# The gate of a routed layer: from a column of the tokens' rows in memory to a scale at the last eviction

## What was changed

The gate's column leaves `x_tokens`, and with it the two stores of gates and the multiplication of each gathered block. The gates stay in SBUF in token order; the second half of them is computed behind `ids`. In the last MLP VectorE copies the four gate columns of a group of 512 tokens to `gate_c` in the middle of the 16 steps, and the four evictions scale by them. Besides, a semaphore `out_done` is raised for each of the first three output banks, so that banks 0 to 2 are evicted as each is finished, not all four at the group's end. And in the expert stage GpSimd copies the list for a block's scatter (`ids_of_block`) before two pieces of the weight split, where it did so behind them.

```diff
-        x_tokens = nc.dram_tensor("x_tokens", [N + P, DM + 1], F32, kind="Internal").ap()
+        x_tokens = nc.dram_tensor("x_tokens", [N + P, DM], F32, kind="Internal").ap()
-        x_blk = sb("x_blk", [P, DM + 1], F32)
+        x_blk = sb("x_blk", [P, DM], F32)
+        gate = sb("gate", [P, B * QT], F32)
+        gate_c = sb("gate_c", [P, TB // P], F32)
...
-            store_gate(0)
...
-            store_gate(1)
...
             pool.wait_ge(x_stored, 16 * (B * H // 2) + DMA_AHEAD)
-            pool.wait_ge(gate_stored, 16 * B)
...
-            def scatter_block(k):
+            def ids_of_block(k):
                 pool.wait_ge(y_stored, k * 16 + DMA_AHEAD)
                 pool.tensor_tensor(dcopy[:, :], zero_i[:, :], zero_i[:, :], ALU.add)
                 pool.drain()
                 pool.tensor_copy(dcopy[:, :], ids[:, bass.ds(k, 1)])
+
+            def scatter_block(k):
                 pool.wait_ge(yev_done, k + 2)
...
                         gather_block(k + 2)
+                        ids_of_block(k)
                         next_weights((9, 13))
                         scatter_block(k)
...
-                act.wait_ge(o_done, tb * CF2 + CF2 + AHEAD)
                 act.wait_ge(stored, tb * 64 + DMA_AHEAD)
+                act.wait_ge(gates_here, tb + 1)
                 for t in (0, 2):
-                    act.activation(o_sb[:, t, :], out_ps[t][:, :], ACT.Copy).then_inc(o_act, 1)
+                    act.wait_ge(out_done, tb * 3 + t + 1)
+                    act.activation(o_sb[:, t, :], out_ps[t][:, :], ACT.Copy, scale=gate_c[:, t:t + 1]).then_inc(o_act, 1)
...
-                pe.wait_ge(gated, k + 1)
+                pe.wait_ge(gathered, k * 16 + 16)
...
+                    if f == CF2 - 1 and t < TB // P - 1:
+                        mm.then_inc(out_done, 1)
...
             slots(1, range(QT))
-            gates(1)
             table(6)
...
             dve.tensor_copy(ids[:, :], ids_f[:, :]).then_inc(ids_done, 1)
+            gates(1)
...
-            def gate_x(k):
-
-                dve.wait_ge(gathered, k * 16 + 16)
-                dve.tensor_scalar(x_blk[:, 0:DM], x_blk[:, 0:DM], x_blk[:, DM:DM + 1], None, ALU.mult).then_inc(gated, 1)
-
-            gate_x(0)
             x_low(0)
...
+                    if f == CF2 // 2:
+                        dve.wait_ge(o_act, tb * 2 + AHEAD)
+                        dve.tensor_copy(gate_c[:, :], gate[:, bass.ds(tb * (TB // P), TB // P)]).then_inc(gates_here, 1)
...
+                dve.wait_ge(stored, tb * 64 + DMA_AHEAD)
+                dve.wait_ge(gates_here, tb + 1)
+                dve.wait_ge(out_done, tb * 3 + 2)
+                dve.tensor_scalar(o_sb[:, 1, :], out_ps[1][:, :], gate_c[:, 1:2], None, ALU.mult).then_inc(o_dve, 1)
                 dve.wait_ge(o_done, tb * CF2 + CF2 + AHEAD)
-                dve.wait_ge(stored, tb * 64 + DMA_AHEAD)
-                for t in (1, 3):
-                    dve.tensor_copy(o_sb[:, t, :], out_ps[t][:, :]).then_inc(o_dve, 1)
+                dve.tensor_scalar(o_sb[:, 3, :], out_ps[3][:, :], gate_c[:, 3:4], None, ALU.mult).then_inc(o_dve, 1)
```

More of the change, by code:

```diff
@@ L112, in attn_moe_mlp @@
         ez = s1("ez", [P, QT, E], F32)
-        gate = s1("gate", [P, B * QT], F32)
         prio = s1("prio", [P, QT, E], F32)
@@ L130, in attn_moe_mlp @@
         in_place = s1("in_place", [P, QT, P], F32)
-        zeros = s1("zeros", [P, DM + 1], F32)
+        zeros = s1("zeros", [P, DM], F32)
         cnt = s1("cnt", [P, E], F32)
@@ L201, in attn_moe_mlp @@
         ss_done, pow_done, z_done, ez_done = sem("ss_done"), sem("pow_done"), sem("z_done"), sem("ez_done")
-        oh_done, rank_done, gate_done = sem("oh_done"), sem("rank_done"), sem("gate_done")
-        placed_done, rows_done, x_stored, pads_stored, gate_stored = (
-            sem("placed_done"), sem("rows_done"), sem("x_stored"), sem("pads_stored"), sem("gate_stored"))
+        oh_done, rank_done = sem("oh_done"), sem("rank_done")
+        placed_done, rows_done, x_stored, pads_stored = (
+            sem("placed_done"), sem("rows_done"), sem("x_stored"), sem("pads_stored"))
         table_done, select_done, ids_ps_done, ids_done = (
@@ L209, in attn_moe_mlp @@
         split_done = [sem(f"split_done{i}") for i in range(4)]
-        gathered, gated, xtr_done, xhi_done, xlo_done = (
-            sem("gathered"), sem("gated"), sem("xtr_done"), sem("xhi_done"), sem("xlo_done"))
+        gathered, xtr_done, xhi_done, xlo_done = (
+            sem("gathered"), sem("xtr_done"), sem("xhi_done"), sem("xlo_done"))
+        gates_here, out_done = sem("gates_here"), sem("out_done")
         h_done, relu_done, htr_done, hhi_done, hlo_done = (
@@ L301, in store_x @@
                 sp.dma_start(dst, x_pair[:, :, :]).then_inc(x_stored, 16)
[L303 to L307, removed]
             half_h = H // 2
@@ L425, in _ @@
                 with pool.If(n == H // 2):
-                    pool.dma_start(y_tokens[N:N + P, :], zeros[:, 0:DM]).then_inc(y_stored, DMA_AHEAD)
+                    pool.dma_start(y_tokens[N:N + P, :], zeros[:, :]).then_inc(y_stored, DMA_AHEAD)
                     norms(0)
@@ L1185, in gates @@
                 dve.drain()
-                dve.reciprocal(at, at).then_inc(gate_done, 1)
+                dve.reciprocal(at, at)
             def rows_to_experts():
@@ L1370, in next_weights @@
                                         low(j, *nxt, e * 16 + j + 1, split_done[j // 4])
-                        next_weights(range(0, 2))
-                        gate_x(k + 1)
-                        next_weights(range(2, 4))
+                        next_weights(range(0, 4))
                         h_low(k, 0)
```

## The computation

```python
# attention (2 batches, 8 heads, 768 positions, 64 wide): x is 1536 tokens x 512
x = np.ascontiguousarray(attn_out.transpose(0, 2, 1, 3)).reshape(B * S, H * D)

# the experts: w1 is 8 x 512 x 1024, w2 is 8 x 1024 x 512
logits = xn @ en.T / tau                      # xn, en: rows divided by their norms
expert_idx = np.argmax(logits, axis=1)
probs = np.exp(logits - logits.max(-1, keepdims=True))
probs /= probs.sum(-1, keepdims=True) + 1e-09
gate_w = probs[np.arange(N), expert_idx]      # one positive number for each token
for e in range(E):
    mask = expert_idx == e
    h = np.maximum(x[mask] @ w1[e], 0.0)
    out[mask] = gate_w[mask, None] * (h @ w2[e])

# the last MLP: w_in is 512 x 2048, w_out is 2048 x 512
h = x @ w_in
g = np.maximum(0.01 * h, h)
return g @ w_out
```

## Where the time went without the edit

| what | value |
|---|---|
| time, median of 3 | 753.87 us (748.91 to 760.83) |
| profiled execution: its time, its span | 750.49 us, 748.8 us |
| busy: PE, DVE, ACT, POOL | 657.7, 362.9, 310.3, 210.2 us |
| PE busy from 214 to 245 us, end of attention and first gather | 9.35 of 31 us |
| PE busy from 245 to 460 us, the experts | 205.81 of 215 us |
| PE busy from 460 to 471 us, last scatter and first load of the last MLP | 3.88 of 11 us |
| PE's waits for other engines, 245 to 459 us | 5.5 us in all, 4.0 of it for VectorE's `hT_lo` |
| stores of x (8, 384 KB each), issue to landing | median 7.8 us |
| store of gates (2, 3 KB each), issue to landing | median 6.8 us |

### Profiler output for the unedited kernel

How to read it: one execution, slowest core, us unless ns; L and a number is a source line. 1 busy time by engine, 2 the same in 40 slices (tenths; PEclk the granted TensorE clock), 3 DMA queues, 4 the chain that set the end, 5 groups by cost and what they waited for, 6 DMA issues and landing times.

```text
span 748.8 us, 12134 instructions
## 1 busy us (share of the span) xinstructions
PE 657.7 (88%) x3270; PEld 547.7 (73%) x3271; DVE 362.9 (48%) x909; ACT 310.3 (41%) x705; POOL 210.2 (28%) x233
## 2 busy tenths in 40 slices
PE   1988889678862899999999994999999999999997
PEld 1877779567752788877878773788878888788885
DVE  4666645876554682267493645333433222332222
ACT  1565645535530672456573643333333222232221
POOL 3654444433540462346473444000000000000000
PEclk9999977798975799999999997799999999999999
DMA  7955446325535393174494445500003000010001
GB/s 177 301 120 127 119 75 151 79 58 109 107 62 200 106 343 112 42 252 175 135 369 161 146 162 152 213 1 0 1 0 113 0 0 0 0 56 0 0 0 56
DMA packets 38260, 80.17 MB, mean 107 GB/s; under 512 B 5144, under 2 KB 13336, under 8 KB 37728
## 3 DMA queue, kind: packets, MB, share of 16 engines
q1 hardware_dynamic: 35440, 70.75, 32.1%
q0 software_dynamic: 2800, 9.19, 3.7%
HBM read 68.91 MB, written 11.02 MB: 107 GB/s over the span
## 4 chain that ended last, share of the span: by engine, by line
PE 40%; issue 26%; POOL 10%; POOLq 10%; DVE 6%; DMA 3%; DVEq 2%; ACT 1%; SPq 0%; ACTq 0%
PE bank L859 11%; PE bank L861 11%; PE bank L860 11%; POOL loB L491 3%; POOL x_blk L445 2%; POOLq L398 2%; POOLq L459 2%; POOL k_lo L399 2%; POOLq L467 1%; DMA x_tokens<-x_pair 1%; POOL loA L491 1%; POOLq L394 1%; PE bank L728 1%; PE bank L917 1%; PE bank L711 1%
## 5 line engine op out<-in xcount | busy, mean ns | idle before, releaser
L1398 DVE TENSOR_TENSOR g_sb<-g_sb,bank 128x512 f32<-128x512 f32 x48 | 33.0, 688 | 144.9 <-ACT g_sb L664 144.9
L664 ACT ACTIVATE g_sb<-bank 128x512 f32<-128x512 f32 x48 | 28.7, 598 | 149.7 <-PE bank L861 149.7
L859 PE MATMUL bank<-yT_hi,hiA 128*128 128x512 f32 x192 | 75.8, 395 | 1.5 <-DVE yT_lo L1389 1.5
L859 PE MATMUL bank<-hiB,gT_hi 128*128 128x512 f32 x192 | 75.4, 393 | 0.5 <-DVE gT_lo L1400 0.3
L860 PE MATMUL bank<-yT_lo,hiA 128*128 128x512 f32 x192 | 75.7, 394 | 0.0
L861 PE MATMUL bank<-yT_hi,loA 128*128 128x512 f32 x192 | 75.5, 393 | 0.0
L860 PE MATMUL bank<-loB,gT_hi 128*128 128x512 f32 x192 | 74.8, 389 | 0.0
L861 PE MATMUL bank<-hiB,gT_lo 128*128 128x512 f32 x192 | 74.8, 389 | 0.0
L523 ACT ACTIVATE p_sb<-s_m,nmax 128x288 f32<-128x288 f32 (+1 forms) x98 | 49.9, 509 | 56.1 <-DVE nmax L1051 55.3
L701 PE MATMUL bank<-k_hi,q_st 128*128 128x288 f32 (+1 forms) x98 | 41.3, 422 | 31.6 <-DVE nmax L1051 17.2
L1338 DVE TENSOR_TENSOR loB<-raw,hiB 128x512 fp32r<-128x512 f32 x64 | 55.9, 908 | 25.4 <-ACT hiB L595 25.1
(11 more groups left out here) (219 smaller groups left out, 1515.1 us busy)
## 6 DMA issues: line engine op xcount, KB each, us to landing
raw<-in_w SPq DMA_DIRECT2D x32, 1024.0 KB, 6.6
k_raw<-in_kT SPq DMA_DIRECT2D x36, 240.0 KB, 4.4
q_raw<-in_qT SPq DMA_DIRECT2D x36, 192.0 KB, 3.9
raw<-in_w_in SPq DMA_DIRECT2D x4, 1024.0 KB, 5.0
raw<-in_w_out SPq DMA_DIRECT2D x4, 1024.0 KB, 11.0
v_sb<-in_v SPq DMA_DIRECT2D x16, 192.0 KB, 4.1
x_tokens<-x_pair SPq DMA_DIRECT2D x8, 384.0 KB, 7.8
y_in<-y_tokens SPq DMA_DIRECT2D x12, 256.0 KB, 3.9
```

Of the source, the lines that this page charges most:

```text
L859: pe.matmul(ps, lhs_hi, rhs_hi, start=first_, stop=False)
```

## Expected

TensorE was taken to bound the kernel inside the expert stage and last MLP; savings where it stands still, 3.5, 1.2 and 1.4 us, sum to 6.1 of 753.87 us, giving 747.8 us, between 742.5 and 754.0.

## Measured

New time over old: 1.0172, so slower.

The changed kernel takes 764.42 us (median of 10, 759.08 to 778.59); the kernel before, in the same series, 760.62 us (747.86 to 769.72). The ratio is 1.0172 with a 95% interval of 1.0106 to 1.0237: slower by 1.7%. (Disturbed executions are left out of the ratios, though not of the medians, so a ratio need not equal the quotient of two medians.) The profiled execution of the changed kernel has a span of 760.7 us.

What follows compares the result with a forecast made beforehand.

Steps and rivals of the forecast that it cites:

- The way from attention to the experts: Before the first gather: without the gates' store the list ends the wait, and the first block's multiplication goes; together 3.5 us.
- The tail: After the last matmul: one eviction of 0.65 us and one store left behind the last bank; about 1.4 us saved.
- The blocks' multiplications: Expert stage: sixteen of a block's seventeen multiplications leave VectorE without moving the end, as TensorE never waits for the gated block.
- The last scatter: End of expert stage: GpSimd's list copy made earlier, where it mostly waits for ScalarE, saves 1.2 us ahead of last MLP.
- The last MLP's start: Way from last scatter to the last MLP's first product: the forecast gave it no term of its own.
- The strongest way to the other side: TensorE's granted clock falls for longer in some stretch after the time shift: about 759 us; slower by over 2%, chance 0.02.

## Review

### Why the prediction was wrong

The main cause of the slowdown is a part of the change that has nothing to do with the gate: GpSimd's copy of the token list for the scatter was moved from behind two pieces of the weight split to right behind the block's gather, and the drain ahead of that copy, an instruction that holds back those behind it, then holds GpSimd until the gather has landed: in the changed kernel the copy began 0.23 to 0.24 us behind the gather's landing in all 16 blocks. With that copy put back and all else of the change kept, the kernel took 0.9937 of the time before (0.9869 to 1.0005); with that copy moved and nothing else changed, it took 1.0172 (1.0053 to 1.029). The whole change has the same ratio (1.0106 to 1.0237), though it has gains to set against the loss; that the two are equal is chance, and the intervals are wide. With the zeroing and the drain left out of the moved copy, it took 0.9924 (0.9842 to 1.0006).

GpSimd's timeline of the kernel before shows the same drain in both places: first in a later block of an expert, right behind the gather (2.53 us), then in an expert's first block, behind the two pieces of the split (0.30 us).

```profile
286.80 1.00 POOL L445 DMA_INDIRECT x_blk<-x_tokens,gcopy  x1 [0.80 <-issue]
287.81 0.21 POOL L466 TENSOR_TENSOR dcopy<-zero_i 128x1 int32<-128x1 int32 x1
290.55 0.31 POOL L468 COPY dcopy<-ids 128x1 int32 x1 [2.53 <-issue]
...
451.42 1.00 POOL L445 DMA_INDIRECT x_blk<-x_tokens,gcopy  x1 [0.80 <-issue]
453.17 1.53 POOL L491 TENSOR_TENSOR loA<-raw,hiA 128x512 fp32r<-128x512 f32 x1 [0.75 <-ACT hiA L595]
455.25 1.72 POOL L491 TENSOR_TENSOR loA<-raw,hiA 128x512 fp32r<-128x512 f32 x1 [0.56 <-ACT hiA L595]
...
457.87 0.29 POOL L468 COPY dcopy<-ids 128x1 int32 x1 [0.30 <-issue]
```

- **The way from attention to the experts, forecast 3.5 us shorter: right.** From attention's last scaling to the first expert product it went from 27.73 to 24.04 us, 3.7 less. The gate's store no longer releases the first gather; the list does, as forecast.
- **The tail, forecast 1.4 us shorter: right, and a little small.** From the last product's end to the end it went from 5.40 to 3.41 us, 2.0 less, since three of the four banks are evicted by the time TensorE is done (0.05 us later) and only one eviction, of 0.75 us, is left.
- **The blocks' multiplications, forecast to leave VectorE without moving the end: right.** With the copy put back the expert stretch is 211.60 us against 211.10 before.
- **The last scatter, forecast 1.2 us earlier: wrong, and this is the step that failed.** The prediction read the copy as 1.2 us of GpSimd's own time that could be moved to a place "where GpSimd mostly waits for ScalarE". It counted the work and not what the drain in it waits for. Nor was the new place such a place: behind the gather GpSimd waited for ScalarE in the kernel before at most 0.75 us ahead of the first piece and 0.56 ahead of the second, and its long waits for ScalarE, up to 5.7 us, stood ahead of the gather. In the kernel before, the drain of an expert's first block was 0.3 to 1.5 us long, because the split pieces, 2.5 us and more, ran between gather and drain and hid most or all of the transfer. In the later blocks of an expert, where nothing stands between them, it was 2.33 to 2.55 us long in the same trace, and these were the rows to read. Moved, it is 2.15 to 4.42 us long in all 16 blocks. The two split pieces and the scatter start that much later in each expert's first block, GpSimd falls behind, the drain ahead of the next gather's copy waits longer for a scatter still under way (40.9 us in all, where it was 26.4), ScalarE waits 29.1 us for scatters to land before it may evict the next output, and TensorE's waits grow from 5.5 to 13.2 us. The expert stretch grew by 9.25 us, the way from the last eviction to the last scatter by 3.65 where 1.2 less was forecast. The work itself was priced about right: with the drain left out, the moved copy brought the last scatter to 2.36 us behind the last eviction, against 3.48 with the copy put back.
- **The last MLP's start, taken as unchanged:** it cost 1.4 us (13.21 against 11.78 us), since the last of its four input loads took 6.43 us on the chain. In the other four kernels the way took 11.76 to 11.98 us. Loads of the output weights were issued right behind the input loads (476.58 us), but so they were in the kernel before (464.14), so why this load was late only here stays open.
- **The strongest way to the other side was named wrongly:** a lower granted clock. TensorE's products in the last MLP took 272.02 and 272.10 us in the two kernels, and the expert stage ran at a granted clock of 0.99 and 0.98, with 1.9 us more of TensorE's busy time beside 7.7 us more of waits.

The sum closes: 3.7 and 2.0 us gained, 9.25, 3.65 and 1.4 us lost give 8.6 us, against 8.7 us between the two traces from attention's last scaling on, 1.2% of the time; the measured interval is 1.1 to 2.4%. What the measured 1.7% has beyond these stretches, if it is more than noise, is not placed. With the copy put back the same sum is 5.25 us to the good, 0.7%, against 0.6% measured; that interval just reaches 1, so the traces and not the timing carry the sign of the gain.

The Trainium skill's page "GPSIMD Engine Reference", section "4. When to use GPSIMD", says that for a DMA issued through GpSimd two of its own cores generate the descriptors. The traces agree so far that issuing a gather keeps GpSimd itself busy, 1.0 us by the median; no run here shows the descriptors. The 2.15 to 4.42 us of the drain right behind it come on top and end with the landing, not with the issue.

### What to carry to other kernels

In these traces GpSimd's drain cost what was in flight ahead of it, not what the copy behind it takes (0.2 to 0.7 us): before an operation with a drain is moved, look in the same trace for the places where that drain already stands behind a transfer, and take its length from there. Here the work between an indirect DMA and the next drain hid the transfer, and moving the drain ahead of that work exposed it. And when a change comes in several parts, price each part by itself, the smallest too: here the gate's removal and the earlier evictions earned some 5 us together, and a reordering beside them lost some 14.

### What the runs showed of the hardware

- On GpSimd a drain right behind an indirect DMA lasted until that transfer had landed. In the kernel with the whole change the copy behind the drain began 0.23 to 0.24 us after the gather's landing in all 16 blocks, while gathers took 3.3 to 6.0 us from issue to landing (median 3.4). A drain behind a scatter did the same: a scatter was issued at 282.20 us, ScalarE was released by its landing at 289.45, and GpSimd's next copy began at 289.67. In the kernel before, where the gather had landed before the drain began, the drain took 0.30 us. With the drain left out, the copy began right behind the gather's issue, which ran from 262.70 to 264.20 us, at 264.21.
- Attention, the same code in the kernel before and in the one with the copy moved alone, ended its last scaling at 217.28 us in one and 235.29 in the other. The granted clock of TensorE from 60 to 120 us was 0.89 and 0.77 there. This spread, larger than the effect under study, is why stretches were compared and not spans.
